# Channel attention and two MLPs: the w_in1 product in three float32r passes, with a longer warm-up and another opening order

## The edit

The product with w_in1 is done in three float32r passes: ScalarE rounds w_in1 and the attention matrix, VectorE takes the rests. The warm-up has eight matmuls in place of six; the loads of chunks 1 and 2 of k and q are halved into pairs of rows. Seven units of the product now stand ahead of group 0 and one inside it. GpSimd makes the first input tile's sums (T1 to T4) and the weight-form sums of layer 1, which VectorE made before. The roundings of w_out1 and of the weight forms move within groups 0 to 5.

```diff
-    WARM = 6
-    AW_FIRST = ((0, 0), (1, 0), None, (2, 0), (0, 1), (1, 1), (3, 0))
+    PAIRED = 3
+    WARM = 8
+    AW_FIRST = ((0, 0), (1, 0), None, (2, 0), (0, 1), (1, 1), (3, 0), (3, 1))
+    AW_INSIDE = (2, 1)
...
-    FORMS_AT = {**{n: 2 + n for n in range(6)}, **{41 + g: STEPS + g for g in range(STEPS)}}
-    WO_AT = {0: (1,), 1: (2,), 2: (3,), 3: (4, 5), 4: (6, 7), **{42 + g: (STEPS + g,) for g in range(STEPS)}}
+    FIRST_FORMS = {n: 2 + n for n in range(6)}
+    FIRST_WO_HI = {0: (0, 1), 1: (2, 3), 2: (4, 5), 3: (6, 7)}
+    FIRST_WO_LO = {0: (0,), 1: (1,), 2: (2, 3), 3: (4, 5), 4: (6, 7)}
+    FORMS_AT = {41 + g: STEPS + g for g in range(STEPS)}
+    WO_AT = {42 + g: STEPS + g for g in range(STEPS)}
...
-            for c in range(1, KQ_LOADS):
+            for c in range(PAIRED):
+                for i in range(GROUP // 2):
+                    for side in range(2 if c > 0 else 1):
+                        load_rows(c, 2 * i, 2, side, pair_loaded[c][i])
+            for c in range(PAIRED, KQ_LOADS):
...  GpSimd
+            def sum_forms(i):
+                src = stage[i % STAGES]
+                pool.wait_ge(aw_staged, 2 * STAGE_ORDER.index((i // 2, 1)) + i % 2 + 1)
+                pool.wait_ge(aw_staged, 2 * STAGE_ORDER.index((i // 2, 0)) + i % 2 + 1)
+                nc.gpsimd.tensor_tensor(src[:, S1, :], src[:, A21, :], src[:, A22, :], ALU.add).then_inc(s_ready, 1)
+                nc.gpsimd.tensor_tensor(src[:, S3, :], src[:, A11, :], src[:, A21, :], ALU.subtract).then_inc(s_ready, 1)
+                pool.wait_ge(s_ready, 4 * i + 1)
+                nc.gpsimd.tensor_tensor(src[:, S2, :], src[:, S1, :], src[:, A11, :], ALU.subtract).then_inc(s_ready, 1)
+                pool.wait_ge(s_ready, 4 * i + 3)
+                nc.gpsimd.tensor_tensor(src[:, S4, :], src[:, A12, :], src[:, S2, :], ALU.subtract).then_inc(s_ready, 1)
...
+            for i in range(STEPS):
+                sum_forms(i)
...  ScalarE
+            def round_wi1(b):
+                act.wait_ge(wi1_loaded[b], 16)
+                if b == 0:
+                    act.wait_ge(chunks_scored, 1)
+                nc.scalar.activation(wi1_hi[:, b], wi1_raw[:, :, b * W:(b + 1) * W], ACT.Copy).then_inc(wi1_hi_ready, 1)
...
+            round_wi1(0)
             round_x(0, B11)
             round_x(0, B21)
...
+            round_wi1(1)
             nc.scalar.activation(table_t[:, 1:2], table_t[:, 1:2], ACT.Exp)
+            round_wi1(2)
+            softmax_exp(0)
+            copy_eT(0)
+            act.wait_ge(scored, 2)
+            nc.scalar.activation(raw[:, 1, :], score_ps[1], ACT.Copy).then_inc(raw_ready, 1)
             round_x(0, T1)
             round_x(0, T2)
             round_x(0, T3)
-            softmax_exp(0)
+            softmax_exp(1)
+            copy_eT(1)
+            round_wi1(3)
+            stage_aw(0, 0)
+            stage_aw(1, 0)
+            stage_aw(0, 1)
+            stage_aw(2, 0)
+            round_forms(0)
+            round_forms(1)
+            stage_aw(1, 1)
             round_x(0, B22)
...
             round_x(0, T4)
...
             for n in range(N):
...
                 snap1(n, w)
+                for i in FIRST_WO_HI.get(n, ()):
+                    round_wo(i)
+                if n == 0:
+                    stage_aw(3, 0)
...
                 snap5(n, w)
                 round_g(n, K11, w)
+                if n == 0:
+                    stage_aw(2, 1)
+                    stage_aw(3, 1)
                 snap2(n, w)
...  VectorE
+            def rest_wi1(b):
+                dve.wait_ge(wi1_hi_ready, b + 1)
+                nc.vector.tensor_tensor(wi1_lo[:, b], wi1_raw[:, :, b * W:(b + 1) * W], wi1_hi[:, b].bitcast(f32),
+                                        ALU.subtract).then_inc(wi1_ready, 1)
+            def rest_eT(m):
+                dve.wait_ge(eT_hi_ready, m + 1)
+                nc.vector.tensor_tensor(eT_lo[:, :, m * P:(m + 1) * P], eT_ps[m],
+                                        eT_hi[:, :, m * P:(m + 1) * P].bitcast(f32), ALU.subtract).then_inc(eT_ready, 1)
...  TensorE
             def aw(b, m):
-                pe.wait_ge(wi1_loaded[b], 16)
-                pe.wait_ge(eT_ready, m + 1)
+                cols = slice(m * P, (m + 1) * P)
+                out = aw_ps[b][m][:, :]
+                pe.wait_ge(wi1_ready, b + 1)
+                pe.wait_ge(eT_ready if b == 1 else eT_hi_ready, m + 1)
                 for i in range(CB):
-                    last = nc.tensor.matmul(aw_ps[b][m][:, :], eT[:, i, m * P:(m + 1) * P],
-                                            wi1_raw[:, i, b * W:(b + 1) * W], start=(i == 0), stop=(i == CB - 1))
+                    nc.tensor.matmul(out, eT_hi[:, i, cols], wi1_hi[:, b, i], start=(i == 0), stop=False)
+                    nc.tensor.matmul(out, eT_hi[:, i, cols], wi1_lo[:, b, i], start=False, stop=False)
+                if b != 1:
+                    pe.wait_ge(eT_ready, m + 1)
+                for i in range(CB):
+                    last = nc.tensor.matmul(out, eT_lo[:, i, cols], wi1_hi[:, b, i], start=False, stop=(i == CB - 1))
                 last.then_inc(aw_summed, 1)
...
                 if n == 0:
-                    aw(2, 1)
+                    aw(*AW_INSIDE)
                 pe.wait_ge(s2_ready, n + 1)
                 up(n, x, S3, T3, False, False).then_inc(u_done[5], 1)
...
-                if n == 0:
-                    aw(3, 1)
```

More of the change, by code:

```diff
@@ L37, in channel_attention_mlps @@
     NORM_AT, QINV_AT, TRANSPOSE_AT = 4, 9, 14
-    SQUARES = ((1, 0), (1, 2), None) + tuple((c, r) for c in range(2, LAST) for r in (0, 2)) + ((LAST, 0), (LAST, 2))
+    SQUARES = tuple((c, r) for c in (1, 2) for r in (0, 2)) + (None,) + tuple((c, r) for c in range(3, LAST) for r in (0, 2)) + ((LAST, 0), (LAST, 2))
     FOLD_4 = SQUARES.index((9, 0))
     FOLD_2 = SQUARES.index((LAST, 2))
-    WARM = 6
-    AW_FIRST = ((0, 0), (1, 0), None, (2, 0), (0, 1), (1, 1), (3, 0))
-    AW_ORDER = ((0, 0), (1, 0), (2, 0), (0, 1), (1, 1), (3, 0), (2, 1), (3, 1))
-    STAGE_ORDER = ((0, 0), (1, 0), (2, 0), (0, 1), (1, 1), (2, 1), (3, 0), (3, 1))
+    PAIRED = 3
+    WARM = 8
+    AW_FIRST = ((0, 0), (1, 0), None, (2, 0), (0, 1), (1, 1), (3, 0), (3, 1))
+    AW_INSIDE = (2, 1)
+    AW_ORDER = tuple(unit for unit in AW_FIRST if unit) + (AW_INSIDE,)
+    STAGE_ORDER = ((0, 0), (1, 0), (0, 1), (2, 0), (1, 1), (3, 0), (2, 1), (3, 1))
     PAIR = 2 * W
@@ L87, in channel_attention_mlps @@
             early_stage = [early[:, a * W:(a + 2) * W].rearrange("p (j n) -> p j n", j=8) for a in (44, 46, 56)]
+        with nc.sbuf_tensor("split", [P, 44 * W], f32r) as split:
+            wi1_hi, wi1_lo = [split[:, a * W:(a + 8) * W].rearrange("p (b i n) -> p b i n", b=STEPS // 2, i=CB) for a in (28, 36)]
         fa_hi, fa_lo = sb("fa_hi", [P, STEPS, FORMS, P], f32r), sb("fa_lo", [P, STEPS, FORMS, P], f32r)
@@ L93, in channel_attention_mlps @@
         xf_hi, xf_lo = (even_hi, odd_hi), (even_lo, odd_lo)
-        work = sb("work", [P, 21 * W])
+        work = sb("work", [P, 20 * W])
         x_raw = work[:, 0:4 * W].rearrange("p (c n) -> p c n", c=CB)
@@ L106, in channel_attention_mlps @@
         sum_t = work[:, 16 * W:18 * W].rearrange("p (k n) -> p k n", k=2)
-        wo_raw = work[:, 20 * W:21 * W].rearrange("p (f n) -> p f n", f=2)
         work_stage = [work[:, a * W:(a + 2) * W].rearrange("p (j n) -> p j n", j=8) for a in (18, 12, 14)]
         stage = [work_stage[0]] + early_stage + work_stage[1:]
-        eT = sb("eT", [P, CB, C])
+        with nc.sbuf_tensor("eT", [P, 2, CB, C], f32r) as eT:
+            eT_hi, eT_lo = eT[:, 0], eT[:, 1]
+        wo_raw = sb("wo_raw", [P, 2, 2, C])[:, 0]
         ident = sb("ident", [P, P])
@@ L138, in channel_attention_mlps @@
         aw_ps = [[bank_x[0], bank_x[1]], [bank_y, bank_z], [sums[0][0], sums[1][0]], [sums[0][1], sums[1][1]]]
-        pair_loaded = [sem(f"pair_loaded{i}") for i in range(GROUP // 2)]
+        pair_loaded = [[sem(f"pair_loaded{c}{i}") for i in range(GROUP // 2)] for c in range(PAIRED)]
         rest_loaded = sem("rest_loaded")
@@ L170, in channel_attention_mlps @@
         eT_summed = sem("eT_summed")
+        eT_hi_ready = sem("eT_hi_ready")
         eT_ready = sem("eT_ready")
+        wi1_hi_ready = sem("wi1_hi_ready")
+        wi1_ready = sem("wi1_ready")
+        chunks_scored = sem("chunks_scored")
         aw_summed = sem("aw_summed")
@@ L241, in store @@
                     sp.dma_start(dst[m * P:(m + 1) * P, base(s):base(s) + n], out_t[:, m, 0:n]).then_inc(out_stored, 16)
-            for i in range(GROUP // 2):
-                load_rows(0, 2 * i, 2, 0, pair_loaded[i])
-            for c in range(1, KQ_LOADS):
+            for c in range(PAIRED):
[3 more added lines that the diff above has]
+            for c in range(PAIRED, KQ_LOADS):
                 rows = GROUP if c < LAST else LAST_ROWS - 1
@@ L248, in _ @@
                     load_rows(c, 0, rows, side, chunk_loaded[c])
-                if c == 1:
```

(102 more changed lines are left out.)

## What the kernel has to compute

```python
qn = q / (np.linalg.norm(q, axis=1, keepdims=True) + 1e-06)     # q, k, v: (1, 6080, 256)
kn = k / (np.linalg.norm(k, axis=1, keepdims=True) + 1e-06)
s = kn.transpose(0, 2, 1) @ qn / tau                            # 256 x 256
s = s - s.max(-1, keepdims=True)
a = np.exp(s)
a /= a.sum(-1, keepdims=True) + 1e-09
x = (v @ a).reshape(6080, 256)
h = x @ w_in1                                                   # 256 x 2048
g = np.maximum(h, 0.0) ** 2
x = g @ w_out1                                                  # 2048 x 256
h = x @ w_in2
g = h * np.clip(h + 3.0, 0.0, 6.0) / 6.0
out = g @ w_out2
```

## The kernel as it stood

| | us |
|---|---|
| median of 3 runs | 1047.63 |
| lowest to highest | 1045.21 to 1048.8 |
| profiled execution | 1047.12 |
| its span in the trace | 1045.2 |
| busy TensorE (PE) | 1038.7 (99%) |
| busy VectorE (DVE) | 780.3 (75%) |
| busy ScalarE (ACT) | 725.1 (69%) |
| busy GpSimd (POOL) | 0.9 (0%) |

### One profiled run, no edit

The page is one execution under the profiler, slowest core; times in us unless marked ns, Lnnn a source line. Parts: engine busy times, 40 slices in busy tenths (PEclk is TensorE's granted clock), DMA queues, the critical chain, the costliest instruction groups (busy, mean ns, idle before and its releaser), DMA issues.

```text
span 1045.2 us, 13630 instructions
## 1 busy us (share of the span) xinstructions
PE 1038.7 (99%) x4572; PEld 857.8 (82%) x4572; DVE 780.3 (75%) x1232; ACT 725.1 (69%) x1274; POOL 0.9 (0%) x8
## 2 busy tenths in 40 slices
PE   9999999999999999999999999999999999999998
PEld 8858888888888888888887888888888888888887
DVE  5878877667667666758988877877877877876765
ACT  6677787767667667768878667667757666665654
POOL 0000000000000000000000000000000000000000
PEclk9999999999999999999999999999999999999999
DMA  9810010101101101101231001011011010000101
GB/s 364 315 41 1 1 69 13 41 1 41 41 1 41 38 0 41 61 1 51 61 99 52 30 11 41 1 41 41 1 41 41 1 39 16 26 1 1 41 1 39
DMA packets 21286, 46.63 MB, mean 45 GB/s; under 512 B 1760, under 2 KB 10976, under 8 KB 21216
## 3 DMA queue, kind: packets, MB, share of 16 engines
q1 hardware_dynamic: 20928, 45.23, 12.1%
q10 hardware_dynamic: 288, 0.52, 0.1%
HBM read 33.29 MB, written 12.45 MB: 44 GB/s over the span
## 4 chain that ended last, share of the span: by engine, by line
PE 96%; DVE 2%; ACT 1%; issue 1%; DMA 0%; ACTq 0%; DVEq 0%
PE sums L870 16%; PE sums L872 16%; PE sums L871 16%; PE bank_x L845 8%; PE bank_x L847 8%; PE bank_x L846 8%; PE bank_y L847 4%; PE bank_y L845 4%; PE bank_y L846 4%; PE sums L787 4%; PE bank_z L847 2%; PE bank_z L845 2%; PE bank_z L846 2%; DMA early<-k 0%; ACT work L393 0%
## 5 line engine op out<-in xcount | busy, mean ns | idle before, releaser
L649 DVE SCALAR_TENSOR_TENSOR g_lo<-work,g_hi 128x512 fp32r<-128x512 f32 (+1 forms) x384 | 261.7, 682 | 56.7 <-ACT g_hi L404 51.0
L870 PE MATMUL sums<-g_hi,wo_hi 128*128 128x512 f32 (+1 forms) x768 | 297.6, 387 | 0.1
L871 PE MATMUL sums<-g_lo,wo_hi 128*128 128x512 f32 (+1 forms) x768 | 297.5, 387 | 0.0
L872 PE MATMUL sums<-g_hi,wo_lo 128*128 128x512 f32 (+1 forms) x768 | 297.5, 387 | 0.0
L393 ACT ACTIVATE work<-work 128x512 f32<-128x512 f32 (+1 forms) x192 | 120.4, 627 | 234.1 <-DVE work L625 187.5
L404 ACT ACTIVATE g_hi<-work 128x512 fp32r<-128x512 f32 (+1 forms) x384 | 235.7, 625 | 21.7 <-DVE work L643 12.9
L870 PEld LDWEIGHTS sums<-g_hi,wo_hi 128*128 128x128 f32 x768 | 144.1, 188 | 29.6 <-DVE g_lo L649 0.4
L871 PEld LDWEIGHTS sums<-g_lo,wo_hi 128*128 128x128 f32 x768 | 144.1, 188 | 28.8
L872 PEld LDWEIGHTS sums<-g_hi,wo_lo 128*128 128x128 f32 x768 | 144.1, 188 | 28.7
L625 DVE TENSOR_TENSOR work<-bank_x,work 128x512 f32<-128x512 f32 (+1 forms) x96 | 65.6, 684 | 83.8 <-PE bank_x L847 46.3
L643 DVE SCALAR_TENSOR_TENSOR work<-work 128x512 f32<-128x512 f32 (+1 forms) x144 | 98.3, 683 | 10.6 <-ACT work L393 0.9
(11 more groups left out here) (126 smaller groups left out, 1340.8 us busy)
## 6 DMA issues: line engine op xcount, KB each, us to landing
early<-k SPq DMA_DIRECT2D x10, 512.0 KB, 12.3
early<-q SPq DMA_DIRECT2D x10, 512.0 KB, 13.1
work<-vT SPq DMA_DIRECT2D x5, 1024.0 KB, 5.3
yT<-work SPq DMA_DIRECT2D x10, 512.0 KB, 2.9
work<-yT SPq DMA_DIRECT2D x5, 1024.0 KB, 5.3
outT<-work SPq DMA_DIRECT2D x10, 512.0 KB, 2.6
work<-w_in SPq DMA_DIRECT2D x4, 512.0 KB, 12.1
early<-w_out SPq DMA_DIRECT2D x4, 512.0 KB, 11.1
```

The lines of the kernel that those rows point to most:

```text
L649: nc.vector.scalar_tensor_tensor(out=g_lo[:, kk, 0:w], in0=gate_t[:, kk, 0:w], scalar=(1.0 if n < HALF_N else 1.0 / 6.0), in1=g_hi[:, kk, ...
L870: nc.tensor.matmul(out, w_hi, a_hi, start=first, stop=False)
L871: nc.tensor.matmul(out, w_hi, a_lo, start=False, stop=False)
L872: ins = nc.tensor.matmul(out, w_lo, a_hi, start=False, stop=final)
```

## Expected

TensorE, busy 99% of the span, was taken as the bound almost everywhere. Gains of 3.5 to 4 us less 2 to 3 us of new waits left some 1.5 us: 1046.1 us, range 1043.3 to 1048.6.

## On the chip

The kernel now needs 0.57% more time.

The changed kernel took 1052.9 us (median of 5 runs, 1051.61 to 1053.0) against 1046.81 us before (5 runs): a ratio of 1.0057, with a 95% interval of 1.0046 to 1.0069. It is slower by about 6 us, and outside the predicted range. The profiled execution took 1051.94 us with a span of 1049.8 us, 4.6 us above the span before.

A forecast was written before the change was run, and what follows sets the result against it.

The forecast's parts named there:

- a pause ahead of group 0: TensorE's 0.40 us pause before the first group, which the prediction said may go too.
- the scores: In the opening's scores, the longer warm-up and half loads may return 0.5 to 1 us of slow TensorE time.
- new waits behind the second snapshot: Group 0's second bank_x snapshot follows about 3.7 us of ScalarE work; 2 to 3 us new waits there and in group 1.
- everything behind the second group: From about the second group of layer 1 on, the program was called nearly the same; only the opening could change.
- the way to the other side: GpSimd's forms over a microsecond late: group 0's whole ScalarE queue slides, ending slower at about 1049.5 us; slower by over 0.3%: 0.15.
- The product's term: w_in1 product: a unit falls from 1.72 to 1.38 us, so eight units save about 2.7 us of TensorE time.

## Afterwards

### Why the prediction was wrong

The prediction was a gain of about 1.5 us on a kernel taken at 1047.6 us: 2.7 us from cheaper passes, 0.4 us from a pause ahead of group 0 (the first 256 hidden columns), 0.5 to 1 us from the scores, less 2 to 3 us of new waits behind the second snapshot. The kernel lost 6 us. Two steps failed on the side of the costs: the work given to GpSimd was charged nothing in the sum, and everything behind the second group was taken as unchanged. On the side of the gains, 3.5 to 4 us were counted and 1.0 us was left when all three losses had been taken back.

**The main cause is the work given to GpSimd.** With the input sums and the weight-form sums back on VectorE, and all else of the change kept but the place of two rests of w_in1, the kernel stood at 1.0015 of before (1.0006 to 1.0025) instead of 1.0057 (1.0046 to 1.0069): about 4.4 us. The traces show two places. First, VectorE's small steps for the norms waited for GpSimd's operations to end. A step on four elements took 0.95 us instead of 0.17, the chain 4.12 us instead of 2.05, and TensorE stood 1.6 us at the diagonal that the chain makes. This ate 1.75 of the 2.05 us that the scores had gained. The prediction had no term for it: it asked how fast GpSimd is, not what VectorE does while it runs. The Trainium skill, page "SBUF — State Buffer", section "SBUF: two separate sides", says that VectorE, with two inputs in SBUF or in a two-port mode, and GpSimd share one pair of ports as an exclusive lock for a whole instruction. The trace agrees: the two slow steps (0.95 and 0.77 us) end within 0.03 us of the GpSimd operation beside them, while a step between them with one input in PSUM took 0.16 us under a running one, and GpSimd's own first sum took 2.19 us instead of 1.26 while VectorE held a 1.22 us operation on two SBUF inputs.

Second, the first weight forms came late. Four sums took 2.26 us on GpSimd (57.69 to 59.95) where VectorE took 1.02. ScalarE's rounding of the first form and VectorE's rest of it follow (to 62.16), and TensorE, which needs that rest, starts at 62.26 after a wait of 1.15 us. ScalarE's queue then holds the rounding of the second form, which waits 1.57 us for GpSimd, and only then a staged unit, for which TensorE waits 1.04 us. With all sums back on VectorE both waits were gone. The prediction had this as the way to the other side, at 1049.5 us, and gave a kernel slower by over 0.3% a chance of 0.15; it is what happened, with the hold-up of VectorE and the later groups on top.

**The term that was about right: the second snapshot.** The forecast was 2 to 3 us of waits in groups 0 and 1; the trace shows 2.69 and 0.68 us, 3.37 us in all. With the snapshot alone put first and GpSimd kept, the ratio fell from 1.0057 to 1.0041; with GpSimd's sums already back it fell from 1.0015 to 1.0005, on two chips. The intervals overlap in both pairs, so the cost, 1.0 to 1.7 us, rests on the traces: the 2.69 us wait went in the first pair, and group 0 fell from 10.11 to 8.16 us in the second. Part of that 1.95 us is the clock, which was granted at 0.50 behind the longer wait and at 1.00 in the other trace. It is the smaller cost.

**A term that was missing: groups 6 and 7.** The prediction held that nothing changes behind the second group. But the change also moves pieces of the next input tile, in lines that the diff above leaves out: one more rest falls into group 7, where VectorE now makes five of them and a sum before the sum that frees TensorE's last product. That sum starts 8.75 us into the group instead of 7.94. The two groups took 21.53 us instead of 20.41. With these pieces back as well, they took 20.44 us, and the time fell by 1.4 us more.

**The gains.** The product's term was right as TensorE's work: a unit took 1.36 us instead of 1.72, and TensorE's busy time fell by 2.6 us. It was wrong as time: even with all three losses taken back, the stretch from the product's start to group 1 was 19.01 us instead of 19.53, because TensorE waits in group 0 where it worked before. The scores gained 2.05 us in the profile, more than the 0.5 to 1 us forecast, but alone, in the kernel before, the longer warm-up and the halved loads gained 1.27 us in the profile and measured 0.9996 (0.9986 to 1.0005). The pause ahead of group 0 did not go but grew from 0.40 to 1.15 us. With all three losses taken back, what is left of the change measured 0.9990 (0.9982 to 0.9999), 1.0 us; how much of that is the product's was not tried apart.

**What stays open.** At the layer change 0.9 us more went in the profile after, where a load of w_out landed 4.7 us after its issue, against 3.3 us before. Over all eight profiles the loss there, against the kernel before, goes with this landing: none at 3.2 and 3.3 us (the kernel with only the snapshot moved, and the one before), 0.6 us at 4.4 (the kernel before with the scores' part alone), 0.8 to 0.9 at 4.6 and 4.7, 1.2 and 1.3 at 5.0 and 5.1. The kernel with only the snapshot moved has the same code there as the changed one, so the loss is not put down to the change; what sets the landing was not tried. The input sums' own price was not separated either: alone on VectorE they gave 1.0048 (1.0033 to 1.0063), because the waits left in group 0, with the clock at 0.50 behind them, took the earlier start.

### What to carry to other kernels

Before work goes to an idle GpSimd, look at what VectorE does in the same microseconds: a chain of tiny dependent steps waits for the end of the running GpSimd operation at each step that collides, and here it took twice its time. In an in-order queue, price each moved piece at the first engine that waits behind it, and do this for every place the diff touches, also small moves far from the main one. Even with TensorE 99% busy, a saving of its work becomes time only where what it needs next is ready earlier too: here 2.6 us of its work went and the kernel was 6 us slower. Compare the group starts one by one, and count what each stretch holds before its lengths are compared.

### What the runs showed of the hardware

TensorE's granted clock fell to 0.50 (1.2 GHz) after pauses of about 1 us. With the input sums alone back on VectorE, TensorE paused 1.01 us, did three matmuls, paused 1.04 us, and from 63.5 to 66.5 us its matmuls started 0.43 us apart instead of 0.23; after a pause of 2.21 us it happened again. With all sums back it was 0.50 from 68 to 70 us, behind a single pause of 2.36 us. The changed kernel's profiled execution had pauses of 1.15, 1.04 and 2.69 us at the same places and kept a clock of 1.00 there, so the same pauses do not always cost this. Its four other executions had a mean clock of 0.997 or 0.998 over the span, against 0.999 or 1.000 in every recorded execution of the kernel before. What this costs the whole kernel is not shown: the fastest of the five (1051.61 us) had 0.998, the profiled one 1051.94 us.

In the change's trace GpSimd took 1.26 to 1.29 us for a 128x512 float32 sum (VectorE 0.68 us) and 0.46 us for 128x128 (VectorE 0.28 us). The Trainium skill, page "GPSIMD Engine Reference", section "3.1 Elementwise — side-by-side cycle accounting", gives 1.96 times VectorE's time for a longer such sum; here it was 1.9 and 1.6 times, as long as neither held the other up.
